# Splitting the expert weights in two pieces instead of four, in a routed mixture of experts after attention

### What does this kernel compute?

```python
def _attn_ref(q, k, v, w1, b1, w2):            # (4, 8, 576, 64)
    scores = scale * np.matmul(q, k.transpose(0, 1, 3, 2))
    ...
    h = np.maximum(x @ w1 + b1, 0.0)
    bias = h @ w2
    scores = scores + bias.transpose(2, 0, 1)[None, :, :, :]
    attn = np.exp(scores - scores.max(-1, keepdims=True))
    attn = attn / (np.sum(attn, axis=-1, keepdims=True) + 1e-09)
    return np.matmul(attn, v)

def _moe_ref(x, w_gate, w_local, w1, w2):      # x (4, 576, 512), w1 (8, 512, 1024), w2 (8, 1024, 512)
    logits = np.einsum('bsd,de->bse', x, w_gate)
    local_gate = 1.0 / (1.0 + np.exp(-np.einsum('bsd,de->bse', x, w_local).squeeze(-1)))
    for b in range(B):
        prev_e = -1
        for s in range(S):
            fresh_e = int(np.argmax(logits[b, s]))
            if s == 0 or local_gate[b, s] < 0.5:
                e = fresh_e
            else:
                e = prev_e if prev_e >= 0 else fresh_e
            prev_e = e
            ...
            h = np.maximum(x[b, s] @ w1[e], 0.0)
            out[b, s] = p[e] * (h @ w2[e])
```

### What does the change do?

All splits of expert weights go in two pieces of 128x2048 instead of four of 128x1024, on GpSimd, ScalarE and VectorE alike. The semaphores count two for each split, and TensorE waits at every second step of w1 and every fourth step of w2.

```diff
@@ sync @@
-                        sp.wait_ge(w1_lo, LEAD + split * PIECES + PIECES // 2 * (i + 1))
+                        sp.wait_ge(w1_lo, LEAD + split * 2 + i + 1)
...
@@ gpsimd @@
-                n = hi.shape[1] // PIECES
-                for i in range(PIECES):
+                n = hi.shape[1] // 2
+                for i in range(2):
                     pool.wait_ge(hi_signal, LEAD + i + 1)
                     nc.gpsimd.tensor_tensor(lo[:, n * i:n * (i + 1), :], rawt[:, n * i:n * (i + 1), :],
                                             hi[:, n * i:n * (i + 1), :].bitcast(F32), ALU.subtract).then_inc(signal, 1)
@@ scalar @@
-                n = hi.shape[1] // PIECES
-                for i in range(PIECES):
+                n = hi.shape[1] // 2
+                for i in range(2):
...
-                            act.wait_ge(raw_in_s[b][i // 2], loads[b] * 16)
-                        src = rawt[:, bass.ds(slot * (PIECES * n) + n * i, n), :]
+                            act.wait_ge(raw_in_s[b][i], loads[b] * 16)
+                        src = rawt[:, bass.ds(slot * (2 * n) + n * i, n), :]
@@ vector @@
-                n = hi.shape[1] // PIECES
-                for i in range(PIECES):
+                n = hi.shape[1] // 2
+                for i in range(2):
...
-                    dve.wait_ge(hi_signal, LEAD + PIECES * (k + 1) + i + 1)
+                    dve.wait_ge(hi_signal, LEAD + 2 * k + i + 3)
@@ tensor @@
                 for d in range(KD):
-                    pe.wait_ge(w1_lo, LEAD + PIECES * (k + 1) + d + 1)
+                    if d % 2 == 0:
+                        pe.wait_ge(w1_lo, LEAD + 2 * k + d // 2 + 3)
...
                     if f % 4 == 0:
                         pe.wait_ge(hT_lo, LEAD + 2 * k + f // 4 + 1)
-                    if f % 2 == 0:
-                        pe.wait_ge(w2_lo, LEAD + PIECES * (k + 1) + f // 2 + 1)
+                        pe.wait_ge(w2_lo, LEAD + 2 * k + f // 4 + 3)
```

More of the change, by code:

```diff
@@ L57 @@
 EMPTY = 1 << 20
-PIECES = 4
 GATE = -1.5 * 2.0 ** -23
@@ L429, in _ @@
                     else:
-                        sp.wait_ge(w2_lo, LEAD + split * PIECES + PIECES // 2 * (i + 1))
+                        sp.wait_ge(w2_lo, LEAD + split * 2 + i + 1)
                     load_w2(b, i, e, {"cond": there})
@@ L662, in split_hi @@
                     slot, loads = run
-                n = hi.shape[1] // PIECES
-                for i in range(PIECES):
+                n = hi.shape[1] // 2
+                for i in range(2):
                     if used is not None:
                         for b in range(2):
-                            act.wait_ge(raw_in_s[b][i // 2], loads[b] * 16)
-                        src = rawt[:, bass.ds(slot * (PIECES * n) + n * i, n), :]
+                            act.wait_ge(raw_in_s[b][i], loads[b] * 16)
+                        src = rawt[:, bass.ds(slot * (2 * n) + n * i, n), :]
                     else:
-                        act.wait_ge(raw_in_s[0][i // 2], 16)
+                        act.wait_ge(raw_in_s[0][i], 16)
                         src = rawt[:, n * i:n * (i + 1), :]
@@ L683, in split_changed @@
                 with act.Else():
-                    act.wait_ge(args[3], LEAD + PIECES * k + PIECES)
-                    act.sem_inc(args[3], PIECES)
+                    act.wait_ge(args[3], LEAD + 2 * k + 2)
+                    act.sem_inc(args[3], 2)
             split_hi(-1, None, w1_in, w1hi, w1raw, w1_hi, None)
@@ L954, in split_lo @@
                 dve.wait_ge(used, LEAD + k)
-                n = hi.shape[1] // PIECES
-                for i in range(PIECES):
+                n = hi.shape[1] // 2
+                for i in range(2):
                     sl = (slice(None), slice(n * i, n * (i + 1)), slice(None))
-                    dve.wait_ge(hi_signal, LEAD + PIECES * (k + 1) + i + 1)
-                    V.tensor_tensor(lo[sl], rawt[:, bass.ds(slot * (PIECES * n) + n * i, n), :], hi[sl].bitcast(F32),
+                    dve.wait_ge(hi_signal, LEAD + 2 * k + i + 3)
+                    V.tensor_tensor(lo[sl], rawt[:, bass.ds(slot * (2 * n) + n * i, n), :], hi[sl].bitcast(F32),
                                     ALU.subtract).then_inc(signal, 1)
@@ L970, in split_changed @@
                 with dve.Else():
-                    dve.wait_ge(args[3], LEAD + PIECES * k + PIECES)
-                    dve.sem_inc(args[3], PIECES)
+                    dve.wait_ge(args[3], LEAD + 2 * k + 2)
+                    dve.sem_inc(args[3], 2)
             dve.wait_ge(routed, 1)
```

### What does the profiler show before the change?

The page is one execution under the profiler, slowest core; times in us unless marked ns, Lnnn a source line. Parts: engine busy times, 40 slices in busy tenths (PEclk is TensorE's granted clock), DMA queues, the critical chain, the costliest instruction groups (busy, mean ns, idle before and its releaser), DMA issues. The chain is left out here.

```text
span 744.9 us, 14085 instructions
## 1 busy us (share of the span) xinstructions
PE 652.5 (88%) x4323; PEld 522.9 (70%) x4323; DVE 389.6 (52%) x805; ACT 347.2 (47%) x731; POOL 198.1 (27%) x175
## 2 busy tenths in 40 slices
PE   4776899999999999999721589999999999999994
PEld 1222788888888878888511578888888888888883
DVE  5997576666655555566489244258822442222220
ACT  4896566666666556556340034248522432222221
POOL 2000524444444444443063111111212121111101
PEclk9999999999999999999955599999999999999999
DMA  3996724444444444441192473144711111111100
GB/s 83 212 226 158 164 60 105 104 104 100 100 99 99 97 95 97 97 102 27 32 369 84 151 259 142 42 154 136 253 42 42 42 35 42 46 38 50 43 5 0
DMA packets 68184, 77.05 MB, mean 103 GB/s; under 512 B 46767, under 2 KB 47279, under 8 KB 68144
## 3 DMA queue, kind: packets, MB, share of 16 engines
q1 hardware_dynamic: 63392, 64.58, 33.3%
q0 software_dynamic: 4080, 11.54, 4.9%
q10 hardware_dynamic: 672, 0.44, 0.2%
HBM read 69.06 MB, written 11.27 MB: 108 GB/s over the span
## 5 line engine op out<-in xcount | busy, mean ns | idle before, releaser
L772 DVE CUSTOM_DVE_ANT_0 sm<-ps_s,bias 128x576 f32<-128x576 f32 x128 | 91.7, 754 | 70.4 <-PE ps_s L1051 70.3
L591 ACT ACTIVATE sm<-sm,negmax 128x576 f32<-128x576 f32 x144 | 111.8, 778 | 3.7 <-DVE negmax L772 3.7
L1221 PE MATMUL ps_pv<-w2hi,hThi 128*128 128x512 f32 x200 | 80.2, 401 | 1.4 <-DVEq L972 1.4
L988 DVE TENSOR_TENSOR hTlo<-ps_s,hThi 128x512 fp32r<-128x512 f32 x50 | 32.2, 686 | 92.3 <-ACT hThi L706 92.2
L1221 PE MATMUL ps_pv<-w2hi,hTlo 128*128 128x512 f32 x200 | 78.3, 391 | 0.0
L1221 PE MATMUL ps_pv<-w2lo,hThi 128*128 128x512 f32 x200 | 78.1, 390 | 0.0
L1122 PE MATMUL ps_pv<-pT,vt 128*64 128x320 f32 (+1 forms) x512 | 69.1, 410 | 4.4 <-DVE pT L795 0.6
L488 POOL CAST ksplit<-raw 128x1152 fp32r<-128x1152 f32 x15 | 17.2, 1145 | 204.5 <-DMA raw<-in_kq_dram 204.4
L1198 PE MATMUL ps_s<-w1hi,xThi 128*128 128x512 f32 x200 | 64.8, 406 | 3.2 <-DVE w1lo L959 1.8
L539 POOL DMA_INDIRECT out_dram<-ysb,sidx x25 | 25.5, 1021 | 156.8 <-ACT ysb L713 150.6
L698 ACT ACTIVATE hsb<-ps_s 128x512 f32<-128x512 f32 x25 | 15.0, 598 | 110.0 <-PE ps_s L1198 100.4
(11 more groups left out here) (187 smaller groups left out, 1301.2 us busy)
## 6 DMA issues: line engine op xcount, KB each, us to landing
w1raw<-in_moe_w_dram SPq DMA_DIRECT2D x18, 1024.0 KB
w2raw<-in_moe_w_dram SPq DMA_DIRECT2D x18, 1024.0 KB
raw<-in_kq_dram SPq DMA_DIRECT2D x32, 432.0 KB, 5.3
bias<-stage SPq DMA_DIRECT2D x32, 288.0 KB, 4.5
raw<-in_kq_dram SPq DMA_DIRECT2D x32, 128.0 KB, 5.0
vt<-in_v_dram SPq DMA_DIRECT2D x32, 128.0 KB, 2.5
tokens_dram<-xl SPq DMA_DIRECT2D x64, 64.0 KB, 1.7
bias_tail<-stage SPq DMA_DIRECT2D x4, 144.0 KB, 2.4
```

The lines of the kernel that those rows point to most:

```text
L591: nc.scalar.activation(probs, probs, ACT.Exp, scale=-1.0, bias=negmax[:, u % 2, hd:hd + 1], accum_out=sums[:, pr % 2, 2 * t + hd:2 * t + h ...
L772: nc.vector.tensor_tensor_reduce(sm[:, u % 2, S * hd:S * (hd + 1)].rearrange("p (a c) -> p a c", a=2), ps_s[:, hd, :, 0:HALF], bias.rearra ...
L988: V.tensor_tensor(hTlo[:, 4 * i:4 * i + 4, :].rearrange("p k t -> p (k t)"), ps_s[:, 1, i, :], hThi[:, 4 * i:4 * i + 4, :].bitcast(F32).re ...
L1221: last = nc.tensor.matmul(ps_pv[:], h[:, f, :], w[:, f, :], start=f == 0 and h is hThi and w is w2hi, stop=f == KF - 1 and h is hTlo)
```

### What were the times without the change?

| | |
|---|---|
| median of 3 runs | 746.66 us (746.51 to 750.22) |
| profiled execution, its own time | 746.66 us |
| span of its profile | 744.9 us |
| TensorE busy over the span | 652.5 us (88%) |
| VectorE, ScalarE, GpSimd busy | 389.6, 347.2, 198.1 us |
| end of the routing chain on VectorE (line 948) | at 416.54 + 0.19 us |
| GpSimd, lo of the first expert's w1 and w2, four pieces each | 9.65 us from 378.33, 9.48 us from 387.94 |
| ScalarE, one hi piece of 128x1024 | 1.06 us |
| VectorE, one lo piece of 128x1024; its 128x512 subtraction xTlo | 1.22 us; 0.69 us |

### What happened to the run time?

The kernel now needs 0.85% more time.

The changed kernel is slower: 754.67 us in the median (752.99 to 755.0, 6 runs) against 747.82 us of the kernel before in the same comparison (746.51 to 750.22, 6 runs). The ratio is 1.0085, with a 95% interval of 1.0062 to 1.0106, which is +6.4 us (4.6 to 7.9 us).

What follows compares the result with a forecast made beforehand. TensorE was taken as full from 435 us, so splits cost only where it waits or the routing is held up. 746.7 + 3 (routing) + 2 (first change) + 0.7 (later changes) = 752.4 us, range 749.8 to 755.5.

Steps and rivals of the forecast that it cites:

- GpSimd's longer pieces hold VectorE up in the routing, +3 us: Routing: GpSimd ends near 398.4 us instead of 397.4, and some 2 us of VectorE's work moves behind that end: +3 us.
- The first lo piece comes 2 us later: First change of expert: one more hi piece (about 1.0 us) and lo half (about 1.05 us) delay TensorE: +2 us.
- Two changes in a row, +0.7 us: Where two expert changes follow each other, TensorE waits 0.3 to 1.1 us for the first lo piece: +0.7 us.
- The strongest way to end on the other side: VectorE not held for whole GpSimd instructions, routing free, first wait only +1.5 us: 748.2 us; chance of within 0.5%: 0.13.

### Why was the prediction right, and which of its steps were not?

**The main cause.** The change costs 6.4 us (4.6 to 7.9). The larger part arises at the first change of expert. TensorE can't go on with tile 1 until the first lo piece of w1 is there; with pieces of twice the size it stood still for 3.71 us instead of 1.78, and in both profiles with that stop its granted clock fell to 1.2 GHz within it, so that the w1 matmuls of the tile took 8.13 us instead of 5.60. With only w1 at a change of expert put in two pieces the kernel took 4.0 us more (2.4 to 5.7), where the longer wait alone explains 1.9. With useless transposes in the changed kernel's wait, which bring the lo piece no earlier, the clock stayed at 2.4 GHz, and only 2.3 us (1.4 to 3.3) of the change's cost were left. The rest is the routing: with only the first expert's split in two pieces the kernel took 1.6 us more (0.3 to 2.8). With only w2 at the changes in two pieces the time was the same (ratio 1.0, 0.9983 to 1.0017). The three parts add up to 5.6 us, within the interval of the whole.

**"Slower, 752.4 us, 749.8 to 755.5": right.** 754.67 us were measured, and the 5.7 us that the sum adds to the kernel before lie near the 6.4 us (4.6 to 7.9) found. Part of this is luck: by the profiles the routing was 1.3 us too high and the two changes in a row 0.6 us too high, while the clock, up to 2.5 us, was missing, so that the errors nearly cancel.

**"GpSimd's longer pieces hold VectorE up in the routing, +3 us": right mechanism, size too high.** The 3 us were made up of 1 us by which GpSimd ends later and some 2 us of VectorE's operations that move behind that end. Four small VectorE operations waited 4.0 to 4.5 us each, where before they and four more waited for pieces of 2.4 us, and the chain took 1.7 us longer. Five operations moved behind GpSimd's end, 1.7 us with their gaps. The other 1.0 us did not come: GpSimd did start later, 1.2 us by the trace (0.2 of it because attention ended later in that profile), but its eight pieces had taken 19.1 us and the four take 18.1, so that it ended only 0.15 us later. The prediction said that GpSimd's work would not be shorter. Why it is shorter is open: it could be an overhead of GpSimd at each piece, or GpSimd's own waits for VectorE, and no run tells the two apart. The Trainium skill, page "SBUF — State Buffer", section "SBUF: two separate sides", describes a pair of ports shared by the two engines: whichever starts first "gets the pair for the whole instruction". The trace agrees: an operation of 0.33 us without GpSimd lasted 4.52 us behind a piece of 4.5.

**"The first lo piece comes 2 us later": right.** The wait grew by 1.93 us. ScalarE's piece took 1.9 us instead of 1.06, and VectorE's 2.29 instead of 1.22.

**The clock was left out.** No term of the sum stood for it, and it is worth 2.5 us in the profiled execution. It could have been asked of the trace of before, where the clock was at 1.2 GHz in tile 0, after a long idle stretch, and matmul pairs took 1.05 us instead of 0.62. The kernel before loses to the clock as well: filling its 1.78 us wait with 12 unused transposes made it 1.3 us faster (0.5 to 2.0) and narrowed its times from 4.2 to 1.4 us. So the clock should cost the change less than 2.5 us on average, but the times fix this only roughly. Filling the long wait took 4.1 us off the changed kernel (6.4 less 2.3), which leaves 2.8 us for the change; with only w1 in two pieces the same reckoning leaves 0.6 us (4.0 less 2.1, less 1.3). These are estimates, with some 2 us of room each. In the profiles the clock stayed up behind the short wait in two executions and fell in one (7.18 us of w1 matmuls instead of 5.60), and it fell in both with the wait of 3.7 us. A fall in the long wait is the dearer one (2.5 us of slow matmuls against 1.6). That it is also likelier is not shown by these profiles, for the moment of the execution plays a part: in all three with a fall the w1 matmuls of tile 0, ahead of the wait, had taken 8.2 us or more, and in the two without one 7.1 to 7.2 us. The Trainium skill, page "TensorE: Matmul & The Clock Gate", section "What's actually happening", says that the gate sets the clock by how busy the engine has been recently and that its measurement runs free of the kernel. By that rule the same program can come out either way, and the runs agree.

**"Two changes in a row, +0.7 us": too high.** TensorE started 0.1 us later there, and 0.2 to 0.3 us in the three other profiles with w1 in two pieces. The prediction allowed for a VectorE that starts up to 0.8 us late. It was not late: it started its lo split 2.1 to 2.3 us ahead of the moment at which TensorE was ready, against 2.1 before, and the piece takes 2.29 us. ScalarE's and VectorE's larger pieces take less time in total (3.7 us for a split against 3.9, and 4.5 against 4.6), which helps here; how much was not tried.

**"The strongest way to end on the other side", that VectorE is not held for a whole GpSimd instruction: ruled out** by the four operations of 4.0 to 4.5 us.

**What of the two profiles does not belong to the change.** Their spans differ by 8.2 us. The w1 matmuls of tile 0 took 7.12 us before and 8.20 after, but eight profiles of kernels that do the same there gave 7.1 to 7.2 us three times and 8.1 to 8.3 us five times, whatever was changed. A tile takes 12.25 us in one profile and 12.29 in another, which makes 0.9 us by the end. It does not go with the change: the kernel before with 12 transposes put in has 12.29, and the changed kernel with 24 has 12.25, though their tiles do the same as in the kernels without them. Why a tile takes the one or the other is open. The 0.3 us saved over the gather are no gain of the change either: that stretch took 6.8 to 7.5 us in the eight profiles, with no relation to the pieces.

**Do the parts add up?** With the long wait filled, the timelines leave routing, wait and two changes in a row, some 3.8 us; less the 1.3 us that the kernel before loses to the clock this makes 2.5 us, and 2.3 were measured. With only w1 in two pieces and its wait filled they leave 2.1 to 2.2 us, less 1.3 some 0.8, and 2.1 us (1.3 to 2.8) were measured, 1.3 us more. But this kernel and the kernel before with its wait filled were run in one comparison, and their medians, 750.40 and 748.19 us, lie 2.2 us apart, as the timelines say. The surplus is in the two ratios, which put them 3.4 us apart, and it is of the size of their intervals.

### What carries over to other kernels?

How far a hand-over is cut up matters where the receiver stands idle for the first piece, and where a short operation of another engine has to slip in between two pieces; where nothing waits, as for w2 here, no difference was measured. When a change lengthens a stop of TensorE, look at the granted clock around it: 1.9 us of waiting brought up to 2.5 us of slow matmuls with it. A profile of each kernel is one draw of such a clock, so compare stretches over several profiles before a difference is put down to the change.

### What did the runs show of the hardware beyond expectation?

- Unused transposes in a wait made the kernel before faster, by 1.3 us (0.5 to 2.0), though they compute nothing: with them the times between 749 and 751 us were gone, and the granted clock stayed at 2.4 GHz in the profile.
- The clock fell to 1.2 GHz some 0.6 us behind a stop of only 1.79 us in one execution, and did not fall in two others with 1.78 us.
- GpSimd's subtraction gained from larger pieces while VectorE worked beside it: 19.1 us for eight pieces of 128x1024 (18.9 in four other profiles), 18.1 us for four of 128x2048.
